# Lone queries' mean of v: from a product of its own to two constant columns of the value product

## The chip, the cores and the metric

The kernel runs on one core of a Trainium2 chip. The metric is the device time of one execution in microseconds; a time is the median of several runs. The engines are TensorE (PE, its weight loads shown apart as PEld), VectorE (DVE), ScalarE (ACT), GpSimd (POOL) and SyncE (SP, which issues most DMAs here).

## The reference

Three stages follow each other. The first is attention with hash buckets: 2 batches, 8 heads, 768 positions, 64 features, all float32. A query sees only keys whose six hash bits equal its own:

```python
mask = q_bucket[:, :, :, None] == k_bucket[:, :, None, :]
scores = scale * np.matmul(q, k.transpose(0, 1, 3, 2))
scores = np.where(mask, scores, -1000000000.0)
scores = scores - np.max(scores, axis=-1, keepdims=True)
attn = np.exp(scores)
attn = attn / (np.sum(attn, axis=-1, keepdims=True) + 1e-09)
return np.matmul(attn, v)
```

A query without any key in its bucket (a lone query) has the same masked score everywhere, so its row of `attn` is 1/768 everywhere and its output is the mean of v over the 768 positions. The result, as 1536 tokens of 512 features, goes through a mixture of 8 experts with one expert per token (gate, two products with a ReLU between, gate weight), and that through a gated two-layer product.

## The kernel before, in words

The five engines run five programs that are written out by hand and meet only at semaphores. The kernel takes the 16 heads one after the other; each engine has a function `head(h)`, with the middle heads in a hardware loop (PE: heads 1 to 12, POOL: heads 3 to 14, counted from 0) and the others written out. Products are done in a split form: a float32 operand is rounded to the reduced type float32r ("hi"), the rest is a second operand ("lo"), and three products hi·hi, lo·hi and hi·lo stand for one.

For head h, PE does in this order: `max_tile` (L1265), six score tiles with rows on the queries, of which DVE takes the row maxima (L945); between them the value product of the head before, `times_v` (L1318 to L1320), and the preparation of the head after (`turn_qk` L1242, `hash_qk` L1251); then `turn_mean` (L1336), `cross(0)` (L1294), `turn_max` (L1279), which turns DVE's negated maxima (`minus_max`, L950 to L953) into rows, `cross(1)`, `turn_back` (L1342 and L1345), and the six pairs of `direct` (L1302) and `cross`, whose scores ACT exponentiates (`exps`, L729).

Of the six tiles of probabilities DVE rounds two (L969, L971). The other four are rounded by ACT (L733), and POOL computes their low parts (L631). `times_v` multiplies v by the probabilities; v has a 65th column of ones, so row 64 of `out_pair` becomes the sum of the probabilities. Its output has 65 partitions and 768 columns over two PSUM banks, in halves of 512 and 256 columns.

The mean of v goes a way of its own. POOL's `sum_v` adds the six chunks of v to one (L600, L603, L605; semaphore `v_summed`). PE's `turn_mean` multiplies that sum by a matrix of 1/768 (`mean_w`), which leaves the mean, one feature per partition, in 128 equal columns of `out_pair` (semaphore `mean_turned`). ACT's `copy_out` waits for that and copies the 65 x 768 output to `out_T` (L737) and the 64 x 128 mean to `mean_T` (L738). `turn_back` turns both so that queries lie on partitions, with the gate weights appended to the identity: six products with 65 rows of `out_T` as weights (L1342) and one with 64 rows of `mean_T` (L1345), each in two passes. DVE's `normalise` (L978 to L985) divides and copies the mean; POOL's `blend_mean` (L611, L615) adds the mean to the rows of lone queries (`alone`, L959) a head later. POOL's `head` ends with `sum_v`; the next `head` of every second head begins with one piece of the low parts of the first expert's weights (`first_low`, L621). The last head has a way of its own for the mean (`last_mean`, `turn_last_mean`).

SP loads v of the next head once POOL has finished with the old one (`load_v`: `v_lo_done` and `v_summed`); behind it on SP's queue stand the store of a finished head's rows and the loads of the next q and k.

Of the kernel before, what the change touches and what calls it, by code (L numbers as in the profile page):

```python
# [19 lines left out]
def hashed_attention_moe_kernel(nc, q, k, v, proj, w_gate, w1, w2, w_in, w_out, out, capacity):  # L20
# [22 lines left out]
    KM = 96  # L43
    KS = 98

    ST = (capacity + P - 1) // P
# [40 lines left out]
    with ctx:  # L87
# [43 lines left out]

        probs = at("probs", [P, C, S], F32)
        probs_lo = at("probs_lo", [P, C, S], F32R, offset=top[0] - 4 * C * S)
        qk_raw = at("qk_raw", [P, 2, C, 2 * D], F32)
# [3 lines left out]
        assert top[0] >= shared + 4 * WC  # L138
        probs_hi = at("probs_hi", [P, C, S], F32R)
        qk_lo = [at(f"qk_lo{i}", [P, S], F32R) for i in range(2)]  # L140
# [7 lines left out]
        out_T = at("out_T", [D + 1, S], F32)  # L148
        mean_T = at("mean_T", [D, P], F32)

# [18 lines left out]
        v_two = at("v_two", [P, D], F32)  # L169
        v_sum = at("v_sum", [P, 2, D], F32)  # L170
        blend = at("blend", [P, C, XW], F32)
# [56 lines left out]
        assert MEAN + XW <= BANK and S <= 2 * BANK - P  # L228
        turn_ps = [prep_ps[:, 0:BANK], prep_ps[:, BANK:2 * BANK]]
# [3 lines left out]
        g_ps = out_ps  # L233
        place_ps = [out_pair[:, S:S + E], score_ps[0][:, 0:E]]
        counts_ps = score_ps[0][:, E:2 * E]
# [3 lines left out]
        def sem(name):  # L239
            return ctx.enter_context(nc.semaphore(name))  # L240
# [8 lines left out]
        gate_in = sem("gate_in")  # L249
        mean_turned = sem("mean_turned")  # L250
        mean_early = sem("mean_early")
# [142 lines left out]
        def _(sp):  # L394
# [148 lines left out]
        def _(pool):  # L543
# [48 lines left out]

            def sum_v(h, first=False, second=False):

                pool.wait_ge(v_in[h.side], h.turn * 16 + 16)
                if not first:
                    pool.wait_ge(v_summed, h.i)
                if not first and not second:
                    pool.wait_ge(turned_back, h.i - 1)
                g.tensor_tensor(v_three[:, :, :], v_raw[:, h.side, 0:3, :], v_raw[:, h.side, 3:6, :],  # L600
                                ALU.add).then_inc(v_step, 1)
                pool.wait_ge(v_step, h.i * 2 + 1)
                g.tensor_tensor(v_two[:, :], v_three[:, 0, :], v_three[:, 1, :], ALU.add).then_inc(v_step, 1)  # L603
                pool.wait_ge(v_step, h.i * 2 + 2)
                g.tensor_tensor(v_sum[:, h.side, :], v_two[:, :], v_three[:, 2, :], ALU.add).then_inc(v_summed, 1)  # L605

# [22 lines left out]
            def low_probs(h, kc):  # L629
                pool.wait_ge(hi_done_a, h.i * BY_AP + (kc - BY_V + 1))  # L630
                g.tensor_tensor(probs_lo[:, kc, :], probs[:, kc, :], probs_hi[:, kc, :].bitcast(F32),  # L631
                                ALU.subtract).then_inc(lo_done_p, 1)
# [75 lines left out]
        def _(act):  # L708
# [15 lines left out]
            def exps(h, c, first):  # L724
                act.wait_ge(scores, h.i * C + (c + 1))
                if c == 0 and not first:

                    act.wait_ge(pv_done, h.i)
                a.activation(probs[:, c, :], exp_ps[c][:, 0:S], ACT.Exp, scale=SCALE).then_inc(exp_done, 1)  # L729

            def high_probs(h, kc):
                act.wait_ge(exp_done, h.i * C + (kc + 1))
                a.activation(probs_hi[:, kc, :], probs[:, kc, :], ACT.Copy).then_inc(hi_done_a, 1)  # L733
# [68 lines left out]
            act.wait_ge(mean_early, 1)  # L802
            a.activation(mean_T[:, :], last_mean_ps, ACT.Copy).then_inc(mean_copied, 1)
            act.wait_ge(mean_back, 1)
# [86 lines left out]
        def _(dve):  # L891
# [73 lines left out]
            def split_probs(h, count=BY_V):  # L965

                for kc in range(count):
                    dve.wait_ge(exp_done, h.i * C + (kc + 1))
                    v.tensor_copy(probs_hi[:, kc, :], probs[:, kc, :]).then_inc(hi_done_v, 1)  # L969
                    dve.wait_ge(hi_done_v, h.i * BY_V + (kc + 1))  # L970
                    v.tensor_tensor(probs_lo[:, kc, :], probs[:, kc, :], probs_hi[:, kc, :].bitcast(F32),  # L971
                                    ALU.subtract).then_inc(lo_done_v, 1)
# [70 lines left out]
            def rank_tokens(b):  # L1043
                ts = slice(b * C, (b + 1) * C)
                dve.wait_ge(r_before, b + 1)
                route(v.tensor_tensor(ranked[:, ts, :], upto_c[:, b, :, :], place_ps[b].unsqueeze(1).to_broadcast([P, C, E]), ALU.add))
# [73 lines left out]
            for kc in range(BY_V + 1, C):  # L1120
                dve.wait_ge(hi_done_a, LAST.i * BY_AP + (kc - BY_V))
                v.tensor_tensor(probs_lo[:, kc, :], probs[:, kc, :], probs_hi[:, kc, :].bitcast(F32),
                                ALU.subtract).then_inc(lo_done_v, 1)
# [105 lines left out]
        def _(pe):  # L1229
            mm = nc.tensor.matmul  # L1230
            pe.wait_ge(setup, setup_first[0])

            halves = ((0, BANK), (BANK, S))

            def turn_qk(h, first=False, second=False):
# [69 lines left out]

            def times_v(h, kc, tail=False):

# [5 lines left out]
                if kc == 0:  # L1313
                    pe.wait_ge(v_lo_done, h.i + 1)
                    pe.wait_ge(out_read, h.i + 2)
                for lo, hi in halves:
                    v_h, v_l = v_hi[:, h.side, kc, :], v_lo[:, h.side, kc, :]
                    mm(out_pair[0:D + 1, lo:hi], v_h, probs_hi[:, kc, lo:hi], start=(kc == 0), stop=False)  # L1318
                    mm(out_pair[0:D, lo:hi], v_l, probs_hi[:, kc, lo:hi], start=False, stop=False)  # L1319
                    ins = mm(out_pair[0:D + 1, lo:hi], v_h, probs_lo[:, kc, lo:hi], start=False, stop=(kc == C - 1))  # L1320
                if kc == C - 1:
                    ins.then_inc(pv_done, 1)

            def last_mean():
                pe.wait_ge(v_summed, HEADS)
                pe.wait_ge(exp_done, HEADS * C)
                mm(last_mean_ps, v_sum[:, LAST.side, :], mean_w[:, :], start=True, stop=True).then_inc(mean_early, 1)

            def turn_last_mean():
                pe.wait_ge(mean_copied, 1)  # L1330
                mm(last_back_ps, mean_T[:, :], back[0:D, LAST.i, 0:XW], start=True, stop=True).then_inc(mean_back, 1)

            def turn_mean(h):

                pe.wait_ge(v_summed, h.i + 1)
                mm(mean_T_ps, v_sum[:, h.side, :], mean_w[:, :], start=True, stop=True).then_inc(mean_turned, 1)  # L1336

            def turn_back(h, last=False):
# [5 lines left out]
                if not last:  # L1344
                    ins = mm(out_ps[0][:, MEAN:MEAN + XW], mean_T[:, :], back[0:D, h.i, 0:XW], start=True, stop=True)  # L1345
                ins.then_inc(turned_back, 1)

            def count(b):
# [10 lines left out]
                last.then_inc(r_before, 1)  # L1359

            def head(h, first=False, last=False, counted=None):


                def values(kc):
                    if not first:
                        times_v(h.prev(), kc)

# [17 lines left out]
                values(5)  # L1385
                if counted is not None:
                    count(counted)
                if not first:
                    turn_mean(h.prev())
                cross(h, 0, last)  # L1390
# [37 lines left out]
            tokens(0)  # L1428
            count(B - 1)
            tokens(B - 1).then_inc(tokens_full, 1)  # L1430
# [154 lines left out]
```

## Time and profile before

| | us |
|---|---|
| median of 3 runs | 805.74 (805.44 to 806.2) |
| profiled execution, span from first to last instruction | 802.1 |
| median of the runs less that span | 3.6 |
| PE busy in the span | 757.7 (94%) |
| DVE, ACT, POOL busy | 441.2, 358.2, 233.0 |

For the profiled execution only the span is given, no time of its own; 3.6 us is what lies around the span if it took as long as the median. The heads fill the first 300 us or so. The mean granted clock of TensorE is 0.981 of full speed. In the timeline a line gives start, length, engine, source line, operation, output and inputs with their shapes, and in brackets the idle time before it and what ended it. In the chain of waits a line gives the start of a piece, its length, the engine, what it writes and the source line; the pieces follow each other without a gap.

### The profile page before, as it was taken

Reading aid. Unit: us, or ns where it says so; the run is one execution under the profiler, and the core shown is the slowest. Engines: PE = TensorE matmul, PEld = TensorE weight load, DVE = VectorE, ACT = ScalarE, POOL = GpSimd, SP = SyncE. Lnnn points to the kernel's source line nnn. Section 1 sums busy time; section 2 is a strip of 40 time slices with the busy share of each in tenths; the row PEclk is TensorE's granted clock in tenths of the full one; section 3 lists DMA queues with packets and bytes.
Section 4 is the critical chain, followed back from the end, with each engine's and each line's share of the span. In section 5 each row is a group of like instructions: output and inputs, shape, how many; then the busy total and the mean of one; then the engine's idle time right before and its main releaser. Section 6 shows DMA issues by size and latency. Waiting matters only on the chain.

```text
span 802.1 us, 11428 instructions
## 1 busy us (share of the span) xinstructions
PE 757.7 (94%) x4141; PEld 623.4 (78%) x4141; DVE 441.2 (55%) x704; ACT 358.2 (45%) x544; POOL 233.0 (29%) x225
## 2 busy tenths in 40 slices
PE   4899999999999995799999999869999999999998
PEld 3677777777777763799999999748888888888886
DVE  5677777877787788456665555533443223222222
ACT  2454656665455552255665555432332323232223
POOL 3257676576767671321211111100000000000000
PEclk9999999999999998699999999979999999999999
DMA  5764445444444302656656765180010100010001
GB/s 119 198 184 107 97 102 118 122 96 113 109 112 97 87 11 79 229 188 214 203 206 216 256 229 196 50 315 2 0 53 1 52 1 1 1 52 1 1 0 53
DMA packets 70035, 85.68 MB, mean 107 GB/s; under 512 B 42191, under 2 KB 44239, under 8 KB 69488
## 3 DMA queue, kind: packets, MB, share of 16 engines
q1 hardware_dynamic: 64656, 74.69, 31.8%
q0 software_dynamic: 2560, 7.34, 2.9%
q10 hardware_dynamic: 2784, 3.18, 1.1%
q8 instruction: 21, 0.34, 0.2%
q14 instruction: 14, 0.11, 0.0%
HBM read 58.76 MB, written 13.63 MB: 90 GB/s over the span
## 4 chain that ended last, share of the span: by engine, by line
PE 87%; ACT 4%; DVE 4%; issue 2%; DMA 2%; POOL 1%; SPq 0%; POOLq 0%; ACTq 0%; DVEq 0%
PE score_ps L1450 11%; PE score_ps L1452 11%; PE score_ps L1451 11%; PE out_pair L1452 7%; PE out_pair L1451 7%; PE out_pair L1450 7%; PE score_ps L1265 4%; PE out_pair L1318 4%; PE out_pair L1320 4%; PE out_pair L1319 4%; PE out_pair L1342 3%; ACT probs L729 3%; PE score_ps L1294 3%; PE prep_ps L1251 2%; PE score_ps L1302 2%
## 5 line engine op out<-in xcount | busy, mean ns | idle before, releaser
L631 POOL TENSOR_TENSOR probs_lo<-probs,probs_hi 128x768 fp32r<-128x768 f32 x60 | 109.3, 1855 | 90.0 <-ACT probs_hi L733 90.0
L1450 PE MATMUL score_ps<-w_hi,h_hi 128*128 128x512 f32 x320 | 126.2, 394 | 0.3 <-DVE h_lo L1214 0.3
L1452 PE MATMUL score_ps<-w_hi,h_lo 128*128 128x512 f32 x320 | 124.7, 390 | 0.0
L1451 PE MATMUL score_ps<-w_lo,h_hi 128*128 128x512 f32 x320 | 124.5, 389 | 0.0
L1207 DVE SCALAR_TENSOR_TENSOR gated<-tclip,out_pair 128x512 f32<-128x512 f32 x48 | 33.0, 688 | 145.4 <-ACT tclip L862 145.4
L1450 PE MATMUL out_pair<-xT_hi,w_hi 128*128 128x512 f32 (+1 forms) x320 | 112.2, 351 | 0.0
L1452 PE MATMUL out_pair<-xT_hi,w_lo 128*128 128x512 f32 (+1 forms) x320 | 110.9, 347 | 0.0
L1451 PE MATMUL out_pair<-xT_lo,w_hi 128*128 128x512 f32 (+1 forms) x320 | 110.9, 347 | 0.0
L862 ACT ACTIVATE tclip<-out_pair,three 128x512 f32<-128x512 f32 x48 | 33.1, 690 | 146.5 <-PE out_pair L1452 146.5
L945 DVE TENSOR_REDUCE rowmax<-score_ps 128x1 f32<-128x768 f32 x96 | 88.7, 951 | 14.8 <-PE score_ps L1265 14.4
L1152 DVE TENSOR_TENSOR w_lo<-w_raw,w_hi 128x1024 fp32r<-128x1024 f32 x72 | 85.9, 1222 | 18.5 <-ACT w_hi L743 18.2
L743 ACT ACTIVATE w_hi<-w_raw 128x1024 fp32r<-128x1024 f32 (+1 forms) x80 | 81.5, 1053 | 0.0
L1450 PEld LDWEIGHTS score_ps<-w_hi,h_hi 128*128 128x128 f32 x320 | 60.1, 188 | 13.1 <-DVE h_lo L1214 1.2
L1318 PE MATMUL out_pair<-probs_hi,v_hi 128*65 128x512 f32 x192 | 66.7, 347 | 3.5 <-POOL probs_lo L631 2.1
L1452 PEld LDWEIGHTS score_ps<-w_hi,h_lo 128*128 128x128 f32 x320 | 60.1, 188 | 12.7
L1451 PEld LDWEIGHTS score_ps<-w_lo,h_hi 128*128 128x128 f32 x320 | 60.1, 188 | 12.0
L1451 PEld LDWEIGHTS out_pair<-xT_lo,w_hi 128*128 128x128 f32 x320 | 60.6, 189 | 7.5
L1450 PEld LDWEIGHTS out_pair<-xT_hi,w_hi 128*128 128x128 f32 x320 | 60.6, 189 | 7.5
L1452 PEld LDWEIGHTS out_pair<-xT_hi,w_lo 128*128 128x128 f32 x320 | 60.6, 189 | 7.4
L1320 PE MATMUL out_pair<-probs_lo,v_hi 128*65 128x512 f32 x192 | 64.7, 337 | 0.0
L1319 PE MATMUL out_pair<-probs_hi,v_lo 128*64 128x512 f32 x192 | 64.5, 336 | 0.0
L729 ACT ACTIVATE probs<-score_ps 128x768 f32<-128x768 f32 x64 | 48.7, 821 | 28.4 <-PE score_ps L1302 28.4
(185 smaller groups left out, 1307.5 us busy)
## 6 DMA issues: line engine op xcount, KB each, us to landing
w_raw<-in_moe_w SPq DMA_DIRECT2D x32, 1024.0 KB, 9.4
w_raw<-in_moe_w_in SPq DMA_DIRECT2D x4, 1024.0 KB, 7.5
w_raw<-in_moe_w_out SPq DMA_DIRECT2D x4, 1024.0 KB, 12.5
qk_raw<-in_q SPq DMA_DIRECT2D x16, 192.0 KB, 3.7
qk_raw<-in_k SPq DMA_DIRECT2D x16, 192.0 KB, 3.9
v_raw<-in_v SPq DMA_DIRECT2D x16, 192.0 KB, 2.5
k_pair<-q_ext SPq DMA_DIRECT2D x16, 192.0 KB, 3.1
k_pair<-qk_lo SPq DMA_DIRECT2D x16, 192.0 KB, 3.3
```

The source lines that it names most:

```text
L631: g.tensor_tensor(probs_lo[:, kc, :], probs[:, kc, :], probs_hi[:, kc, :].bitcast(F32), ALU.subtract).then_inc(lo_done_p, 1)
L729: a.activation(probs[:, c, :], exp_ps[c][:, 0:S], ACT.Exp, scale=SCALE).then_inc(exp_done, 1)
L743: a.activation(w_hi[side][:, cols], w_raw[side][:, cols], ACT.Copy).then_inc(whi_done, 1)
L862: a.activation(tclip[:, s % 2, :], g_ps[s % 2], ACT.Relu, bias=three[:, :]).then_inc(g_clip, 1)
L945: v.reduce_max(rowmax[:, h.side, c:c + 1], score_ps[c % 2][:, 0:S], AX.X).then_inc(max_taken, 1)
L1152: return v.tensor_tensor(w_lo[side][:, cols], w_raw[side][:, cols], w_hi[side][:, cols].bitcast(F32), ALU.subtract)
L1318: mm(out_pair[0:D + 1, lo:hi], v_h, probs_hi[:, kc, lo:hi], start=(kc == 0), stop=False)
L1319: mm(out_pair[0:D, lo:hi], v_l, probs_hi[:, kc, lo:hi], start=False, stop=False)
L1320: ins = mm(out_pair[0:D + 1, lo:hi], v_h, probs_lo[:, kc, lo:hi], start=False, stop=(kc == C - 1))
L1450: mm(out_tile, lhs[0], rhs[0], start=first, stop=False)
L1451: mm(out_tile, lhs[0], rhs[1], start=False, stop=False)
L1452: return mm(out_tile, lhs[1], rhs[0], start=False, stop=last)
```

## The change

The probability tiles get 8 more columns a chunk, of which two are used: columns 768 and 769 of `probs_hi` and `probs_lo` are set once to the two parts of 1/768, by two added operations of DVE's setup. The second half of the value product runs over 258 columns instead of 256, so that column 768 of `out_pair` holds the mean of v (and 1 in row 64). `turn_mean`, its semaphore and the sums of v on POOL go, except for the last head's. ACT's `copy_out` waits for the value product (`pv_done`) and fills `mean_T` by a broadcast of the one column to 128; `mean_T` has 65 rows, and so has the product of it in `turn_back`. `load_v` no longer waits for the sums. The counting product of the router, which stood between the value product and `turn_mean` in one head, now itself increments `pv_done`, and DVE no longer waits for `r_before` there.

```diff
+    SU = S + 2
+    SP = S + 8
...
-        probs = at("probs", [P, C, S], F32)
+        probs = at("probs", [P, C, SP], F32)
...
-        mean_T = at("mean_T", [D, P], F32)
+        mean_T = at("mean_T", [D + 1, P], F32)
-        mean_T_ps = out_pair[0:D, 2 * BANK - P:2 * BANK]
+        mean_T_ps = out_pair[0:D + 1, S:S + 1]
...
                 if not first:
                     sp.wait_ge(v_lo_done, h.i - 1)
-                    sp.wait_ge(v_summed, h.i - 1)
...
                 if not first and not second:
                     blend_mean(h.prev().prev())
-                sum_v(h, first, second)
+                if last:
+                    sum_last_v()
...
             def copy_out(h):
-                act.wait_ge(mean_turned, h.i + 1)
+                act.wait_ge(pv_done, h.i + 1)
                 a.activation(out_T[:, :], out_pair[0:D + 1, 0:S], ACT.Copy)
-                a.activation(mean_T[:, :], mean_T_ps, ACT.Copy).then_inc(out_copied, 1)
+                a.activation(mean_T[:, :], mean_T_ps.to_broadcast([D + 1, P]), ACT.Copy).then_inc(out_copied, 1)
...
             v.tensor_scalar(v_hi[:, :, :, D], zeros[:, 0:2 * C].rearrange("p (a c) -> p a c", a=2), 1.0, None, ALU.add)
+            step(v.tensor_scalar(probs_hi[:, :, S:SU], zeros[:, 0:2 * C].rearrange("p (c n) -> p c n", n=2), 1.0 / S, None, ALU.add))
+            step(v.tensor_scalar(probs_lo[:, :, S:SU], probs_hi[:, :, S:SU].bitcast(F32), -1.0, 1.0 / S, ALU.mult, ALU.add))
...
+            halves_u = ((0, BANK), (BANK, SU))
-                for lo, hi in halves:
+                for lo, hi in halves_u:
                     v_h, v_l = v_hi[:, h.side, kc, :], v_lo[:, h.side, kc, :]
...
                 if kc == C - 1:
+                    if counted is not None:
+                        ins = count(counted)
                     ins.then_inc(pv_done, 1)
...
-            def turn_mean(h):
-
-                pe.wait_ge(v_summed, h.i + 1)
-                mm(mean_T_ps, v_sum[:, h.side, :], mean_w[:, :], start=True, stop=True).then_inc(mean_turned, 1)
...
-                    ins = mm(out_ps[0][:, MEAN:MEAN + XW], mean_T[:, :], back[0:D, h.i, 0:XW], start=True, stop=True)
+                    ins = mm(out_ps[0][:, MEAN:MEAN + XW], mean_T[:, :], back[:, h.i, 0:XW], start=True, stop=True)
...
                 values(5)
-                if counted is not None:
-                    count(counted)
-                if not first:
-                    turn_mean(h.prev())
                 cross(h, 0, last)
```

## Rows read from the trace of the kernel before

**Rows 1.** Timeline of ACT: the first exponentials of two heads that follow each other.

```profile
208.65 1.51 ACT L729 ACTIVATE probs<-score_ps 128x768 f32<-128x768 f32 x2 [1.81 <-PE score_ps L1302]
226.43 1.51 ACT L729 ACTIVATE probs<-score_ps 128x768 f32<-128x768 f32 x2 [1.81 <-PE score_ps L1302]
```

**Rows 2.** Timeline of DVE and the weight loads, one middle head.

```profile
205.19 0.17 DVE L953 TENSOR_TENSOR negmax_hl<-negmax,negmax_hl 128x6 fp32r<-128x6 f32 x1
205.48 0.33 PEld L1279 LDWEIGHTS prep_ps<-identr,negmax_hl 128*2 128x2 f32 x6 [0.29 <-issue]
```

**Rows 3.** Timeline of POOL and DVE, the same head.

```profile
196.00 7.29 POOL L631 TENSOR_TENSOR probs_lo<-probs,probs_hi 128x768 fp32r<-128x768 f32 x4 [6.08 <-ACT probs_hi L733]
204.15 0.90 POOL L611 TENSOR_TENSOR blend<-alone,mean_sb 128x432 f32<-128x432 f32 x1
204.29 0.80 DVE L950 TENSOR_SCALAR negmax<-rowmax 128x6 f32<-128x6 f32 x1
205.25 1.11 POOL L615 TENSOR_TENSOR x_rows<-x_rows,blend 128x432 f32 x1 [0.19 <-POOL blend L611]
```

**Rows 4.** Chain of waits, the same head: start, us, what, how many.

```profile
204.60 0.36 PE out_pair L1336 x2
204.97 0.55 PE score_ps L1294 x2
206.40 1.29 PE out_pair L1342 x12
207.70 0.37 PE out_pair L1345 x2
208.06 0.91 PE score_ps L1302 x4
209.32 0.36 PE prep_ps L1302 x2
```

**Rows 5.** Groups by line, first 330 us: shapes, count | busy, mean ns | idle before.

```profile
L1342 PE MATMUL out_pair<-back,out_T 65*128 (+1 forms) x192 | 23.5, 272 | 0.9 <-ACT out_T L808 0.9
L1345 PE MATMUL out_pair<-back,mean_T 64*128 (+1 forms) x30 | 6.6, 300 | 0.0
```

**Rows 6.** Chain of waits, the start of the same head.

```profile
196.21 0.66 PE prep_ps L1242 x6
196.86 0.23 PE out_pair L1318
197.09 0.23 PE out_pair L1319
197.56 0.12 PE out_pair L1318
```

**Rows 7.** Timeline of the second head.

```profile
42.59 0.72 DVE L950 TENSOR_SCALAR negmax<-rowmax 128x6 f32<-128x6 f32 x1
42.68 0.59 POOL L600 TENSOR_TENSOR v_three<-v_raw 128x192 f32<-128x192 f32 x1
43.89 0.52 PE L1279 MATMUL prep_ps<-identr,negmax_hl 128*2 128x128 f32 x6
```

**Rows 8.** Timeline of POOL, DVE and PE, start of the next middle head.

```profile
207.83 2.40 POOL L621 TENSOR_TENSOR w_lo<-w_raw,w_hi  x1
210.94 0.96 DVE L971 TENSOR_TENSOR probs_lo<-probs,probs_hi 128x768 fp32r<-128x768 f32 x1
212.78 0.39 PE L1318 MATMUL out_pair<-probs_hi,v_hi 128*65 128x512 f32 x1
```

**Rows 9.** Timeline of DVE in the setup.

```profile
9.94 0.18 DVE L1095 TENSOR_SCALAR v_hi<-zeros 128x12 fp32r<-128x12 f32 x1
11.93 1.07 DVE L933 TENSOR_SCALAR k_ext<-prep_ps,above,weight 32x768 fp32r<-32x768 f32 x1 [0.65 <-PE prep_ps L1251]
```

**Rows 10.** Timeline of POOL and DVE, the third head.

```profile
61.90 1.10 POOL L615 TENSOR_TENSOR x_rows<-x_rows,blend 128x432 f32<-128x432 f32 x1
61.95 1.06 DVE L953 TENSOR_TENSOR negmax_hl<-negmax,negmax_hl 128x6 fp32r<-128x6 f32 x1
```

More of the change, by code:

```diff
@@ L130, in hashed_attention_moe_kernel @@
         top[0] = shared
-        probs = at("probs", [P, C, S], F32)
-        probs_lo = at("probs_lo", [P, C, S], F32R, offset=top[0] - 4 * C * S)
+        probs = at("probs", [P, C, SP], F32)
+        probs_lo = at("probs_lo", [P, C, SP], F32R, offset=top[0] - 4 * C * SP)
         qk_raw = at("qk_raw", [P, 2, C, 2 * D], F32)
@@ L227, in hashed_attention_moe_kernel @@
         MEAN = C * (XW + 1)
-        assert MEAN + XW <= BANK and S <= 2 * BANK - P
+        assert MEAN + XW <= BANK and SU <= 2 * BANK
         turn_ps = [prep_ps[:, 0:BANK], prep_ps[:, BANK:2 * BANK]]
@@ L591, in _, with sum_last_v @@
             pool.wait_ge(x_done, 2)
-            def sum_v(h, first=False, second=False):
-                pool.wait_ge(v_in[h.side], h.turn * 16 + 16)
-                if not first:
[L597 to L600, printed above, removed]
+            def sum_last_v():
+                pool.wait_ge(v_in[LAST.side], LAST.turn * 16 + 16)
+                g.tensor_tensor(v_three[:, :, :], v_raw[:, LAST.side, 0:3, :], v_raw[:, LAST.side, 3:6, :],
                                 ALU.add).then_inc(v_step, 1)
-                pool.wait_ge(v_step, h.i * 2 + 1)
+                pool.wait_ge(v_step, 1)
                 g.tensor_tensor(v_two[:, :], v_three[:, 0, :], v_three[:, 1, :], ALU.add).then_inc(v_step, 1)
-                pool.wait_ge(v_step, h.i * 2 + 2)
-                g.tensor_tensor(v_sum[:, h.side, :], v_two[:, :], v_three[:, 2, :], ALU.add).then_inc(v_summed, 1)
+                pool.wait_ge(v_step, 2)
+                g.tensor_tensor(v_sum[:, :], v_two[:, :], v_three[:, 2, :], ALU.add).then_inc(v_summed, 1)
             def blend_mean(h):
@@ L630, in low_probs @@
                 pool.wait_ge(hi_done_a, h.i * BY_AP + (kc - BY_V + 1))
-                g.tensor_tensor(probs_lo[:, kc, :], probs[:, kc, :], probs_hi[:, kc, :].bitcast(F32),
+                g.tensor_tensor(probs_lo[:, kc, 0:S], probs[:, kc, 0:S], probs_hi[:, kc, 0:S].bitcast(F32),
                                 ALU.subtract).then_inc(lo_done_p, 1)
@@ L802, in _ @@
             act.wait_ge(mean_early, 1)
-            a.activation(mean_T[:, :], last_mean_ps, ACT.Copy).then_inc(mean_copied, 1)
+            a.activation(mean_T[0:D, :], last_mean_ps, ACT.Copy).then_inc(mean_copied, 1)
             act.wait_ge(mean_back, 1)
@@ L968, in split_probs @@
                     dve.wait_ge(exp_done, h.i * C + (kc + 1))
-                    v.tensor_copy(probs_hi[:, kc, :], probs[:, kc, :]).then_inc(hi_done_v, 1)
+                    v.tensor_copy(probs_hi[:, kc, 0:S], probs[:, kc, 0:S]).then_inc(hi_done_v, 1)
                     dve.wait_ge(hi_done_v, h.i * BY_V + (kc + 1))
-                    v.tensor_tensor(probs_lo[:, kc, :], probs[:, kc, :], probs_hi[:, kc, :].bitcast(F32),
+                    v.tensor_tensor(probs_lo[:, kc, 0:S], probs[:, kc, 0:S], probs_hi[:, kc, 0:S].bitcast(F32),
                                     ALU.subtract).then_inc(lo_done_v, 1)
@@ L1121, in _ @@
                 dve.wait_ge(hi_done_a, LAST.i * BY_AP + (kc - BY_V))
-                v.tensor_tensor(probs_lo[:, kc, :], probs[:, kc, :], probs_hi[:, kc, :].bitcast(F32),
+                v.tensor_tensor(probs_lo[:, kc, 0:S], probs[:, kc, 0:S], probs_hi[:, kc, 0:S].bitcast(F32),
                                 ALU.subtract).then_inc(lo_done_v, 1)
@@ L1304, in direct, with times_v @@
                 ins.then_inc(scores, 1)
-            def times_v(h, kc, tail=False):
+            def times_v(h, kc, tail=False, counted=None):
                 if kc < BY_V or tail:
@@ L1321, in times_v @@
                 if kc == C - 1:
+                    if counted is not None:
+                        ins = count(counted)
                     ins.then_inc(pv_done, 1)
             def last_mean():
-                pe.wait_ge(v_summed, HEADS)
+                pe.wait_ge(v_summed, 1)
                 pe.wait_ge(exp_done, HEADS * C)
-                mm(last_mean_ps, v_sum[:, LAST.side, :], mean_w[:, :], start=True, stop=True).then_inc(mean_early, 1)
+                mm(last_mean_ps, v_sum[:, :], mean_w[:, :], start=True, stop=True).then_inc(mean_early, 1)
             def turn_last_mean():
                 pe.wait_ge(mean_copied, 1)
-                mm(last_back_ps, mean_T[:, :], back[0:D, LAST.i, 0:XW], start=True, stop=True).then_inc(mean_back, 1)
-            def turn_mean(h):
-                pe.wait_ge(v_summed, h.i + 1)
-                mm(mean_T_ps, v_sum[:, h.side, :], mean_w[:, :], start=True, stop=True).then_inc(mean_turned, 1)
+                mm(last_back_ps, mean_T[0:D, :], back[0:D, LAST.i, 0:XW], start=True, stop=True).then_inc(mean_back, 1)
             def turn_back(h, last=False):
@@ L1358, in count @@
                                   start=(b0 == 0), stop=(b0 == B - 1))
-                last.then_inc(r_before, 1)
+                return last
             def head(h, first=False, last=False, counted=None):
@@ L1365, in values @@
                     if not first:
-                        times_v(h.prev(), kc)
+                        times_v(h.prev(), kc, counted=counted)
                 def prepare(step, **how):
@@ L1428, in _ @@
             tokens(0)
-            count(B - 1)
+            count(B - 1).then_inc(r_before, 1)
             tokens(B - 1).then_inc(tokens_full, 1)
```

15 lines of the change are left out of this document (7 added, 8 removed).

## The prediction

> **What bounds the kernel now.** The change touches only the sixteen heads of attention, so I read one head. The timeline of ScalarE (ACT) first: the first exponential of a head starts at 208.65 and that of the next at 226.43, a period of 17.78 us [rows 1]. The chain of waits for that stretch names TensorE (PE) nearly everywhere, and PE is busy without a gap, so by the busy share each product removed from PE would count in full. That reading is wrong. The timeline of weight loads beside VectorE (DVE) shows it: the six small products of `turn_max` (L1279) load their first weights at 205.48, 0.12 us after DVE's `negmax_hl` (L953) ends at 205.36 [rows 2], and the same 0.11 to 0.12 us stands between the two in all ten heads from the fourth on that lie in PE's loop. PE waits there for DVE, although the profile lists the idle time of 0.29 us as issue and not as a wait.
>
> What holds DVE is GpSimd (POOL). Its four `probs_lo` (L631) start when ACT hands over the first rounded tile and run without a break from 196.00 to 203.29, then come `low_v` and the blend product L611, 204.15 to 205.05. DVE's `negmax` (L950, six columns) starts at 204.29 and needs 0.80 us: it ends at 205.09, with L611 [rows 3]. So the loop that sets the period is: `direct(h, 0)` on PE, exponentials on ACT, rounding on ACT, four `probs_lo`, `low_v` and L611 on POOL, `negmax` on DVE, then on PE `turn_max`, `cross(1)`, `turn_back`, `direct(h, 0)`. Only what is cut out of this loop moves the time.
>
> **The change part by part.**
>
> *The product of the mean, `turn_mean` (L1336), goes.* On the chain it takes 0.36 us, and the pair of `cross(0)` behind it 0.55 where an ordinary pair takes 0.36 [rows 4], so PE is relieved of 0.36 + 0.19 = 0.55 us a head, 15 times (the groups count 30 passes, two a product, for L1345 [rows 5], and as many for L1336). But it stands ahead of `turn_max`, outside the loop: DVE's result comes at the same time, and PE waits 0.55 us longer. Worth: 0 a head, 0.55 if DVE's end moved too. I take 0.
>
> *The mean's weights get 65 rows instead of 64 (`mean_T`, L1345).* This is inside the loop. The twelve passes over `out_T`, whose weights have 65 rows, take 1.29 us, 0.107 each; the two passes of L1345 with 64 rows, the same kind of product with one column less, take 0.37 instead of 0.215. The next four products (`direct`, L1302) take 0.91 where two ordinary pairs are 0.72 [rows 4, 5]. After the change L1345 has the shape of the twelve before it. If the odd shape makes both losses, 0.155 + 0.19 = 0.345 us a head go. Bounds: nothing, if the losses belong to a short last product, and 0.345. That a float32 product alone makes the exit loss is spoken against by the transposes L1242 (float32, 128 rows): the product behind them takes the ordinary 0.23 [rows 6]. They are one-pass products, though, so this end stays open. I take 0.345: 15 x 0.345 = 5.2 us.
>
> The Trainium skill, TensorEngine Tiling (Array Packing), section Tiling Modes, says that a change of tiling mode, not of tile alone, drains TensorE; its modes go by 64 and 128 rows and columns. By that rule 64 rows pay on the way in and out and 65 do not, which is the sum above; without it the exit loss would remain and the gain be 2.3 us. The trace bears it out for L1345, and not for the 64-column L1319 between 65-column products, which takes the ordinary 0.23 [rows 6].
>
> *The three sums on POOL go* (L600, L603, L605). From the third head on they follow the blend, and POOL then waits for ACT: 0. In the second head there is no blend, and L600 (42.68 to 43.27) directly follows `low_v` while `negmax` runs 0.72 us, to 43.31 [rows 7]. Without it `negmax` ends when `low_v` does, about 0.5 us sooner, and PE, rid of `turn_mean`, can use that: `turn_max` at 43.89 - 0.55 = 43.34. What is late next is the copy of `out_T` on ACT, which starts only when the value product is done; so I count 0.4 us, between the bounds 0 and 0.55 and nearer to the upper one.
>
> *POOL's weight split L621 moves up* by the time of the sums, in seven heads. It may then hold DVE's small `alone` (L959) for up to its 2.40 us, so that normalising and rounding follow later. The cover: DVE's first `probs_lo` ended at 211.90 in a head where L621 already delayed it, and PE starts the product that takes it at 212.78 [rows 8]; of the 0.88 us between, 0.5 remain in the shorter loop. Cost 0; without that cover up to 2.40 us in each of these heads.
>
> *Two more columns in 18 products a head.* 256 columns take 0.12 and 512 take 0.23 us [rows 6]; 258 lie between. By width two columns cost 0.001 us, 0.016 a head, hidden in PE's new wait ahead of `turn_max`. The upper end (a 512-wide price) would be 18 x 0.11 = 2.0 us a head, of which 0.55 is covered. I take the near row: 0.
>
> *Moved waits.* `copy_out` waits for the value product, 0.36 us earlier; ACT had nothing else to do, and the following `copy_max` waits for `turn_max` anyway. The broadcast copy of one column writes as many elements as the old copy of 128: 0. The counting product keeps its place on PE and now releases `pv_done`; behind it stands `cross(0)` as before. On SyncE's queue the load of v waits for `low_v` alone, and the store of x and the loads of q and k queued behind it go out earlier too; they were not late.
>
> *Two setup steps on DVE.* A neighbour of that size takes 0.18 us; two with their waits are 0.4, in front of L933, before which DVE idled 0.65 for PE [rows 9]. Cost 0; were they of the size of a 1.07 us step, 2.1 - 0.65 = 1.5.
>
> **Sum.** 15 x 0.345 + 0.4 = 5.6 us. The profiled execution spans 802.1 us; the median of the runs is 805.74, so 3.6 us lie around the span if it is a typical one. The span becomes 796.5 and the time 800.1. Routing, experts and the last stage hang on the end of the heads and move up whole.
>
> **The rivals.**
>
> *The exit loss stays* (a two-pass float32 product makes it, whatever its rows). For it: the pair behind `turn_mean` (128 rows) loses the same 0.19 [rows 4]. Against it: the transposes [rows 6]. 15 x 0.155 + 0.4 = 2.7: 803.0.
>
> *The change gives PE room and nothing else*: both losses remain with 65 rows, for instance because they belong to the last product of such a run. Then 0.4 us in the second head is all: 805.3.
>
> *PE's busy time counts after all*: if `negmax` slipped in ahead of the blend once PE is early, 15 x (0.55 + 0.345) = 13.4, plus 0.4: 791.9. Against it: all that DVE waits for before `negmax` lies before the removed product.
>
> *Slower: DVE loses the gap between POOL's two blend operations.* `negmax_hl` (L953) starts at 205.19, POOL's second operation L615 at 205.25 [rows 2, 3]: it gets through with 0.06 us to spare. In the third head L615 starts first, at 61.90, and L953 (61.95) takes 1.06 instead of 0.17 [rows 2, 10]. The loop body of POOL changes with the removal of the sums. If the twelve heads of that loop lost the gap, each would lose 0.89: 10.7 us against the 5.6, so 810.8. It decides once L615 starts 0.06 us sooner after L611. Against it: nothing between the two is edited.
>
> The Trainium skill, SBUF — State Buffer, section SBUF: two separate sides, calls the port that VectorE and GpSimd share an exclusive lock, held for the whole instruction of whoever starts first. The third head agrees, with its 1.06 us; by that rule a small shift would cost the whole of L615, which is this rival.
>
> **How the numbers follow.** Forecast 800.1, chance 0.66, own range 798.8 to 801.5 (the second head's 0.4 within its bounds, and the start of the expert stage, whose waits may fall a little differently). Exit loss stays 0.14; room and nothing else 0.09; PE counts 0.03; slower 0.08, with which the 512-wide price of the columns is counted. The range from 798.6 to 803.6 holds the forecast and the first rival, 0.80. What cannot be told from no change is about 0.2%, 1.6 us. Faster: 0.66 + 0.14 + 0.03 = 0.83; the same 0.09; slower 0.08.
>
> **What would show it.** Period of the exponentials in the middle heads 17.43 instead of 17.78. L1345's two passes 0.21 on the chain, the products behind them 0.72 for four. The weights of L1279 still 0.12 behind L953, now with about 0.5 us of idle time on PE. L1336 gone, with no gain of its own. `negmax` still ends with L611. Wrong if the period stays at 17.78, if it falls by 0.9, or if L953 grows to 1 us in the middle heads.

## The result and the profile after

The changed kernel took 801.5 us (median of 4 runs, 798.7 to 802.43), the kernel before beside it 805.59 (4 runs, 805.16 to 806.2): a ratio of 0.995, 95% interval 0.9932 to 0.9967. A later set gave 800.26 (12 runs) against 803.76 (23 runs), 0.9959 (0.9948 to 0.997). So it gains 3.5 to 4.1 us between the medians, against 5.6 predicted, and comes out at 801.5 against 800.1. The profiled execution spans 799.4 us, at a mean granted clock of 0.974.

Timeline of the changed kernel, for a head like that of [rows 1 to 3]: ACT, DVE, POOL and the products of `turn_max`.

```profile
201.48 0.91 POOL L607 TENSOR_TENSOR blend<-alone,mean_sb 128x432 f32<-128x432 f32 x1
201.66 0.76 DVE L947 TENSOR_SCALAR negmax<-rowmax 128x6 f32<-128x6 f32 x1
202.52 0.17 DVE L950 TENSOR_TENSOR negmax_hl<-negmax,negmax_hl 128x6 fp32r<-128x6 f32 x1
202.58 1.11 POOL L611 TENSOR_TENSOR x_rows<-x_rows,blend 128x432 f32 x1 [0.19 <-POOL blend L607]
202.81 0.34 PEld L1280 LDWEIGHTS prep_ps<-identr,negmax_hl 128*2 128x2 f32 x6 [0.80 <-issue]
202.82 0.53 PE L1280 MATMUL prep_ps<-identr,negmax_hl 128*2 128x128 f32 x6 [0.49 <-DVE negmax_hl L950]
...
203.64 2.36 POOL L617 TENSOR_TENSOR w_lo<-w_raw,w_hi  x1
203.72 2.32 DVE L956 TENSOR_SCALAR alone<-rowmax 128x6 f32<-128x6 f32 x1 [1.03 <-POOL x_rows L611]
...
205.70 1.51 ACT L726 ACTIVATE probs<-score_ps 128x768 f32<-128x768 f32 x2 [1.52 <-PE score_ps L1303]
...
223.15 0.81 ACT L726 ACTIVATE probs<-score_ps 128x768 f32<-128x768 f32 x1 [1.52 <-PE score_ps L1303]
```

The heads come every 17.45 us instead of 17.78. `negmax` (L947) still ends with the blend (L607, 202.39; L947, 202.42), the weights of `turn_max` still load 0.12 us behind L950 (202.69), and PE now shows the wait that was hidden before: 0.49 us. GpSimd's weight split L617 does hold `alone` (2.32 us for six columns), as feared, and it costs nothing here: the heads with it and without it come equally fast, every 17.43 to 17.51 us.

Chain of waits, the same head, against [rows 4]:

```profile
203.34 0.40 PE score_ps L1295 x2
203.74 1.29 PE out_pair L1340 x12
205.04 0.22 PE out_pair L1343 x2
205.26 0.74 PE score_ps L1303 x4
```

The mean's two passes take 0.22 instead of 0.37, the four products of `direct` behind them 0.74 instead of 0.91. Both losses of the 64-row shape are gone: 0.15 on the way in and 0.17 on the way out. In the groups [rows 5] its mean falls from 300 ns to that of its neighbours:

```profile
L1340 PE MATMUL out_pair<-back,out_T 65*128 (+1 forms) x192 | 23.5, 272 | 0.9 <-ACT out_T L805 0.9
L1343 PE MATMUL out_pair<-back,mean_T 65*128 (+1 forms) x30 | 5.8, 275 | 0.0
```

So the mechanism is there, and still a third or so of the sum is missing. Two profiles of the kernel before and three of the changed one (the first of each and those of the experiments) show where, stretch by stretch, in us:

| stretch | before | after | difference of means | predicted |
|---|---|---|---|---|
| start to third head's first exponential | 66.31, 65.21 | 66.04, 65.27, 66.47 | +0.2 | -1.1 |
| from there to the 15th head's (12 periods) | 213.46, 213.43 | 209.50, 209.60, 209.55 | -3.9 | -4.1 |
| to the last head's | 18.55, 18.55 | 18.00, 18.00, 18.00 | -0.55 | -0.35 |
| to the first transposes of the experts | 30.25, 30.31 | 30.85, 30.86, 30.97 | +0.6 | 0 |
| to the last product of the experts | 189.60, 188.85 | 189.41, 188.85, 189.21 | -0.1 | 0 |
| to the end of the span | 283.93, 285.15 | 285.60, 285.12, 285.40 | +0.8 | 0 |
| span | 802.1, 801.5 | 799.4, 797.7, 799.6 | -2.9 | -5.6 |

The middle of the attention did what was predicted. The gain was lost at both ends: in the start, where 1.1 us was predicted and nothing is seen, in a tail that is 0.6 us longer each time, and in the last stage.

### The profile page after: what moved, and what is told of

Its sections match the earlier page's. It is cut to its first block, busy times and chain, and to the rows that moved or that the text cites. A ratio compares the mean times of both kernels' runs of the same rounds, so it can differ in the third digit from the quotient of the medians.

```text
span 799.4 us, 11247 instructions
## 1 busy us (share of the span) xinstructions
PE 747.1 (93%) x4111; PEld 620.2 (78%) x4111; DVE 444.3 (56%) x706; ACT 358.2 (45%) x544; POOL 214.4 (27%) x180
## 4 chain that ended last, share of the span: by engine, by line
PE 79%; DVE 9%; issue 4%; ACT 3%; DMA 3%; POOL 1%; SPq 0%; DVEq 0%; ACTq 0%; POOLq 0%
PE score_ps L1445 11%; PE score_ps L1446 11%; PE score_ps L1447 11%; PE out_pair L1446 7%; PE out_pair L1445 7%; PE out_pair L1447 7%; PE score_ps L1266 3%; PE out_pair L1340 2%; PE prep_ps L1252 2%; DVE rowmax L942 2%; PE out_pair L1319 2%; ACT probs L726 2%; PE out_pair L1321 2%; PE out_pair L1320 2%; PE score_ps L1303 2%
## 5 line engine op out<-in xcount | busy, mean ns | idle before, releaser
L1152 DVE TENSOR_TENSOR w_lo<-w_raw,w_hi 128x1024 fp32r<-128x1024 f32 x72 | 85.9, 1223 | 18.6 <-ACT w_hi L740 18.3
L1319 PE MATMUL out_pair<-probs_hi,v_hi 128*65 128x512 f32 x192 | 66.7, 348 | 4.4 <-POOL probs_lo L627 2.4
L726 ACT ACTIVATE probs<-score_ps 128x768 f32<-128x768 f32 x64 | 48.8, 822 | 24.8 <-PE score_ps L1303 24.8
```

What stands on the lines that cost most here:

```text
L726: a.activation(probs[:, c, 0:S], exp_ps[c][:, 0:S], ACT.Exp, scale=SCALE).then_inc(exp_done, 1)
L1152: return v.tensor_tensor(w_lo[side][:, cols], w_raw[side][:, cols], w_hi[side][:, cols].bitcast(F32), ALU.subtract)
```

## The experiments

**Two halves: rows only, removal only.** The change bundles one edit inside the loop (65 rows) with one outside it (no `turn_mean`). `e1_rows_only` does the first alone in the kernel before, with row 64 of `mean_T` set to zero once:

```diff
-        mean_T = at("mean_T", [D, P], F32)
+        mean_T = at("mean_T", [D + 1, P], F32)
...
-     mm(out_ps[0][:, MEAN:MEAN + XW], mean_T[:, :], back[0:D, h.i, 0:XW], ...)
+     mm(out_ps[0][:, MEAN:MEAN + XW], mean_T[:, :], back[:, h.i, 0:XW], ...)
```

> The kernel before with one thing of the change: mean_T gets a 65th row, set to zero once in the set-up, and the mean's product in turn_back takes all 65 rows. turn_mean, its three sums on GpSimd and every wait stay as they were. Theory (the odd 64-row float32 product costs 0.155 us on the way in and 0.19 us on the way out, inside the loop that sets the period): the two passes take 0.21 instead of 0.36 on the chain, the four products of direct(h,0) behind them 0.72 instead of 0.91, and the heads come every 17.44 us instead of 17.79 (after: 17.46). That gives 15 x 0.33 = 5 at the last head, and 3.5 to 5 us of the whole, 801 to 802.3. Rival (the gain of the change is the removed turn_mean product, 15 x 0.36 = 5.4 us of TensorE's time): the period stays at 17.79 and the time within 0.7 us of before, 805 to 806.

Measured: 799.92 us, ratio 0.9952 (0.9932 to 0.9971), as fast as the whole change. The chain of waits of this kernel, same kind of head:

```profile
201.79 0.36 PE out_pair L1337 x2
202.15 0.55 PE score_ps L1295 x2
202.70 0.51 PE prep_ps L1280 x6
203.21 0.39 PE score_ps L1295 x2
203.60 1.29 PE out_pair L1343 x12
204.90 0.22 PE out_pair L1346 x2
205.12 0.74 PE score_ps L1303 x4
```

`turn_mean` (L1337) and the pair behind it still cost their 0.36 and 0.55, the mean's passes and `direct` are down to 0.22 and 0.74, and the period is 17.51 (mean of 11). The rival, by which the removed product was the gain, falls.

`e2_removal_only` is the changed kernel with `mean_T[0:D, :]` and `back[0:D, ...]` in that product, 64 rows again.

> The changed kernel with one thing undone: the mean's product in turn_back takes the first 64 rows of mean_T and of back again. turn_mean and the sums of v stay removed, the constant columns stay. Theory (turn_mean stood ahead of a wait for VectorE's negmax_hl, so its removal only lengthens that wait): the heads come every 17.78 us, as before, TensorE waits at turn_max some 0.5 us longer than before, and what is left is the second and third heads' sums on GpSimd: 0.4 to 1 us at the first heads, a time of 804.3 to 806. Rival (TensorE's busy time counts; turn_mean removed is worth 0.36 in each head): a period of 17.43 and 800.5 to 802, as fast as the changed kernel or faster.

Measured: period 17.76; chain `turn_max` 0.52, then 1.29, 0.37 and 0.91, as in [rows 4], and the wait of PE beside it:

```profile
204.67 0.77 DVE L947 TENSOR_SCALAR negmax<-rowmax 128x6 f32<-128x6 f32 x1
...
205.54 0.17 DVE L950 TENSOR_TENSOR negmax_hl<-negmax,negmax_hl 128x6 fp32r<-128x6 f32 x1
...
205.84 0.52 PE L1280 MATMUL prep_ps<-identr,negmax_hl 128*2 128x128 f32 x6 [0.50 <-DVE negmax_hl L950]
```

0.55 us of TensorE's work a head became 0.50 us of waiting. The time was worse than either theory allowed: 808.42 (12 runs, 803.55 to 810.85), ratio 1.005 (1.0032 to 1.0068). The runs follow the clock: 803.6 to 805.7 where the mean granted clock was 0.979 or 0.981, 807.6 to 810.9 where it was 0.964 to 0.975. The mean clock alone does not explain that: beside them the kernel before took 801.8 to 805.0 in its runs at 0.974 to 0.977. A second profile was to show why.

> The kernel with only the removal once more, for one profile: its timed runs (median 808.4) lay above those of the kernel before (803.8), though its profiled run (805.2) showed the same period of 17.76. Theory A (TensorE's clock: the runs with a mean granted clock of 0.979 or more took 803.6 to 805.7, those with 0.964 to 0.973 808 to 811): where this profile has the lower mean clock, a further stretch at half clock shows, and the period is still 17.76. Theory B (the removal slows the heads in most executions): a period over 17.9.

Measured: 805.83, clock 0.979, period 17.75, except one head of 18.92. There a stretch at half clock lies in the middle of the heads, where no other profile has one (PEclk, the granted clock as a share of full speed, is the third figure from the end):

```profile
100.00:105.00 5.00, 5.00 (x27) 4.42 (x26) 4.53 (x8) 2.74 (x4) 2.52 (x2) 0.73 0.52 118
105.00:110.00 5.00, 5.00 (x30) 4.06 (x30) 3.72 (x5) 4.32 (x7) 1.15 (x1) 0.93 0.13 52
110.00:115.00 5.00, 5.00 (x30) 3.87 (x29) 3.73 (x5) 2.00 (x3) 5.00 (x4) 1.00 0.57 118
```

So the theory of the clock holds for what could be seen, 1.2 us; none of the runs over 807 has a profile. Whether they met such stretches or slower heads, and why this kernel should do so more often, stays open.

**The same shape on the other side.** `e3_turn_mean_65` gives `turn_mean` of the kernel before 65 columns (`v_sum` one column wider, zero).

> The kernel before with turn_mean's product given 65 columns instead of 64 (a zero 65th column of v_sum), so that the product with 64 columns between 65-column ones is gone; the 64-row product in turn_back stays. Theory (the loss belongs to a change of 64 to 65 on either side of the array for float32): the product takes 0.21 to 0.22 us for its two passes instead of 0.36, the first pair of cross(h,0) behind it no longer 0.36 but some 0.2 nearer, and the period and the time don't move (17.79; 805 to 806), since turn_max waits for negmax_hl all the same. Rival (only odd rows cost; the 0.36 of that product is its operands or the count of its columns): its spacing stays at 0.36.

Measured: 802.11 in its one run (the kernel before beside it ran from 801.78 to 806.84), period 17.78. Timeline:

```profile
203.18 0.38 PE L1338 MATMUL out_pair<-mean_w,v_sum 128*65 128x128 f32 x2
...
203.32 0.60 PE L1296 MATMUL score_ps<-qk_lo,k_pair 128*128 128x512 f32 x2
...
203.93 0.17 DVE L955 TENSOR_TENSOR negmax_hl<-negmax,negmax_hl 128x6 fp32r<-128x6 f32 x1
...
204.22 0.52 PE L1281 MATMUL prep_ps<-identr,negmax_hl 128*2 128x128 f32 x6 [0.31 <-DVE negmax_hl L955]
```

The pair of `cross(0)` starts 0.14 us behind the product instead of 0.36, and PE waits 0.31 us at `turn_max`. An odd 64 on the column side of a float32 product loses too. The Trainium skill, TensorEngine Tiling (Array Packing), section Tiling Modes, says that a change of mode drains TensorE, and lists modes of 64 beside those of 128 for rows and for columns. Rows and columns of the float32 products agree; the 64-column product L1319 between 65-column ones, of rounded operands, does not [rows 6].

**The clock at the ends.** `e0_after_again`, `e6_before_again` and `e7_after_third` are the two kernels as they are.

> The changed kernel as it is, once more, for the part of the gain that its first profile lost behind the heads. Theory A (chance of the clock: in that profile the first products of the last stage stood 0.43 us apart at a granted clock near half, from 524 to 531 us, and the end of the expert stage came 4.4 us earlier while the end of the span came 2.7 earlier): the loss varies from execution to execution, so a second profile either shows the same stretch and about 801.2, or full clock there and 799 to 799.8; the timed runs spread over 2 us or more, as they did (798.7 to 802.4, before 805.2 to 806.2). Theory B (it belongs to the changed kernel): the last stage starts at half clock again, the runs lie within 0.6 us of 801.5. In both the period is 17.46.

> The kernel before as it is, for a second profile. Open is how much of the first difference behind the heads (from the first exponential of the last head to the end: 503.8 us before, 505.9 and 504.8 in two profiles of the changed kernel) belongs to the kernels. Theory (the clock's chance, the same for both): 503.5 to 506, with full clock again 4 or 6.4 us after the first product of the last stage. Rival (the change makes that part longer by 1 us): 503.8 within 0.2, full clock after 4.2 us, as in the first profile.

> The changed kernel as it is, for a third profile beside the second one of the kernel before. Theory (the clock's chance): from the first exponential of the last head to the end 503.5 to 506, period 17.46. Rival (the change makes that part longer by 1 us): 504.6 or more, with the clock full 6.4 us or more after the first product of the last stage.

Measured: the table above; the 12 runs of the changed kernel lie between 799.48 and 801.95. From the first exponential of the last head to the end the kernel before took 503.8 and 504.3 us, the changed one 505.9, 504.8 and 505.6. Part of that is chance: TensorE is idle for over 10 us ahead of the last stage, its granted clock falls to half (1.2 GHz), and how long it stays there after the first product differs. First profile of the kernel before, then its second (PEclk as above):

```profile
527.00:529.00 2.00, 0.55 (x3) 0.55 (x4) 0.00 (x0) 0.00 (x0) 0.00 (x0) 0.50 1.00 377
529.00:531.00 2.00, 1.44 (x8) 1.04 (x6) 0.69 (x1) 1.14 (x2) 0.00 (x0) 0.50 1.04 387
531.00:533.00 2.00, 2.00 (x10) 1.82 (x11) 0.93 (x2) 0.71 (x3) 0.00 (x0) 0.57 1.02 375
533.00:535.00 2.00, 2.00 (x10) 1.65 (x9) 1.63 (x3) 1.49 (x2) 0.00 (x0) 1.00 1.05 396
```

```profile
525.00:527.00 2.00, 0.19 (x1) 0.19 (x2) 0.00 (x0) 0.00 (x0) 0.00 (x0) 0.50 0.99 373
...
531.00:533.00 2.00, 2.00 (x7) 1.61 (x6) 1.46 (x3) 1.64 (x3) 0.00 (x0) 0.50 1.04 386
533.00:535.00 2.00, 2.00 (x10) 1.59 (x9) 1.15 (x1) 0.00 (x0) 0.00 (x0) 0.93 1.05 388
```

With the first product at 528.46 the first was back at full clock after 4.3 us (0.57 in a window of 2 us is 1.7 us at half), the second (526.81) after 6.5, the three of the changed kernel after 6.9, 6.4 and 6.8; the stage takes 273.64 us in the first and 274.6 to 274.9 in the other four. So 1 us of the loss between the first two profiles was luck of the one before, not the change. Over the five profiles it is 0.6 of the 0.8 in the table; the other 0.2 is idle time ahead of the stage (10.3 and 10.5 us before, 10.5 to 10.8 after). Luck is not quite all that is left: of the profiles of the other kernels one is early too (`e3_turn_mean_65`, 4.0 us) and seven are late, so that two of the four with `turn_mean` are early and none of the nine without it. That the change makes the late return likelier is not excluded. The other rival holds in part: 0.6 us ahead of the experts comes with every profile of the changed kernel (below).

**What holds the loop now.** If `negmax` bounds the loop only because GpSimd's blend holds it, then the blend behind it must give what removing `turn_mean` could not. `e4a_blend_behind` on the changed kernel:

```diff
             def blend_mean(h, behind=None):
+                if behind is not None:
+                    pool.wait_ge(negmax_ready, behind.i + 1)
...
                 if spare:
+                    pool.wait_ge(f_step, h.i)
                     spare()
...
-                    blend_mean(h.prev().prev())
+                    blend_mean(h.prev().prev(), h)
```

> The changed kernel with two waits added on GpSimd: the blend of a head starts only when negmax_hl of that head is done, and the spare sum first_low starts only when `alone` of the head before is found. Theory (behind the change the loop is set by negmax, whose first step is held by the blend: 0.76 us where it takes 0.17 alone, while TensorE waits 0.5 us at turn_max): the step takes 0.17, negmax_hl is done 0.6 us sooner, TensorE arrives at turn_max last or nearly so, and the heads come every 16.9 to 17.1 us instead of 17.46; 12 x 0.45 = 5.4 us off the changed kernel, 794 to 796.5 where that takes 800.3. Rival (the two of them only change places: find_alone now waits for the blend, first_low runs into normalise, and VectorE is late for the roundings of the probabilities): a period of 17.3 or more in the loop, 798 to 803.

Measured: period 17.10 in the loop. Timeline of one head:

```profile
215.97 0.17 DVE L950 TENSOR_SCALAR negmax<-rowmax 128x6 f32<-128x6 f32 x1
...
216.25 0.17 DVE L953 TENSOR_TENSOR negmax_hl<-negmax,negmax_hl 128x6 fp32r<-128x6 f32 x1
...
216.54 0.52 PE L1283 MATMUL prep_ps<-identr,negmax_hl 128*2 128x128 f32 x6
216.66 0.91 POOL L609 TENSOR_TENSOR blend<-alone,mean_sb 128x432 f32<-128x432 f32 x1 [0.73 <-DVE negmax_hl L953]
```

`negmax` takes 0.17, and the two engines now arrive nearly together: the products of `turn_max` still start 0.12 us behind L953 (216.42), but PE shows no idle time ahead of them. But the time is 801.47, ratio 0.9959 (0.9944 to 0.9973), no better than the changed kernel: two heads take 19.54 and 19.57. There the router's work stands on DVE behind `alone`, which now waits for the blend, and the second subtraction of DVE meets GpSimd's first low part:

```profile
218.92 0.17 DVE L959 TENSOR_SCALAR alone<-rowmax 128x6 f32<-128x6 f32 x1 [2.51 <-POOL x_rows L613]
...
224.85 7.98 POOL L629 TENSOR_TENSOR probs_lo<-probs,probs_hi 128x768 fp32r<-128x768 f32 x4 [5.97 <-ACT probs_hi L733]
225.01 2.48 DVE L971 TENSOR_TENSOR probs_lo<-probs,probs_hi 128x768 fp32r<-128x768 f32 x1
```

Both theories were half right: against the changed kernel 0.36 us in each of ten periods was won and 2 x 2.1 (19.55 instead of 17.46) given back. `e5_router_between` moves, in this kernel, the two pieces of router work (`pick(0)`, `scan(0)`) between `negmax` and `alone`, where DVE waits 2.5 us anyway.

> The kernel with the blend behind negmax, and with the router's two pieces of VectorE work (pick, scan), which stand behind `alone` of two heads, moved between negmax and `alone` of the same heads, where VectorE waits 2.5 us for the blend. Theory (the loss of 2.46 us in each of these two heads comes from that work being late behind the late `alone`: normalise, the roundings, and the second subtraction, which then meets GpSimd's first low part and takes 2.48 us instead of 0.96): all heads come every 17.1 us, and the time is 4 to 5 us under that of the kernel with the blend behind, 795.5 to 798. Rival (the two pieces only wait in the new place for GpSimd's two blend sums, and `alone` comes as late): the two heads still take 19 us or more, and the time stays at 800 to 802.

Measured: 795.84, ratio 0.9895 (0.9878 to 0.9912); every period from the third head to the 15th 17.03 to 17.13. In the same head the subtraction now ends before GpSimd starts:

```profile
218.88 0.16 DVE L959 TENSOR_SCALAR alone<-rowmax 128x6 f32<-128x6 f32 x1
...
222.35 0.96 DVE L971 TENSOR_TENSOR probs_lo<-probs,probs_hi 128x768 fp32r<-128x768 f32 x1
...
223.91 1.84 POOL L629 TENSOR_TENSOR probs_lo<-probs,probs_hi 128x768 fp32r<-128x768 f32 x1 [5.97 <-ACT probs_hi L733]
```

Two other places for GpSimd's work: `e4b_blend_first` puts the blend ahead of the four low parts (with the same wait ahead of `first_low`), `e4c_low_later` is the first of this group with `first_low` waiting for `out_read` instead of `f_step`.

> The changed kernel with the blend of a head moved ahead of that head's four low parts of the probabilities on GpSimd, into the 3.5 to 4.8 us in which GpSimd waits for ScalarE's first rounding there; first_low waits for `alone` as in the kernel with the blend behind. Theory (negmax alone counts): its first step takes 0.17, the period falls to 16.9 to 17.1, 794 to 797. Rival (the port is asked for in the new place too: the blend's two sums now stand against VectorE's first rounding and subtraction, which grow from 0.56 and 0.96 to 1.5 or more, and the value product, which today starts 1 us behind them, waits): a period of 17.3 to 18, 798 to 806.

> As the kernel with the blend behind negmax, but first_low waits until normalise has read its products (out_read), so that it stands against VectorE's roundings and not against normalise. Theory: as there, 16.9 to 17.1, and within 1 us of it. Rival (first_low of 2.4 us then holds the rounding and, ending past 209.5, the first of the four low parts on GpSimd): in every second head 0.5 to 1 us longer, 797 to 801.

`e4b`: 797.28, ratio 0.9908 (0.9894 to 0.9922), period 17.4 (17.3 in the last four). `negmax` takes 0.17, and the port is indeed asked for in the new place: DVE's first rounding 1.31 and subtraction 1.76 us. That costs 0.3 of the period, not all of it. `e4c`: 811.22, ratio 1.009 (1.0075 to 1.0104), every second head 19.5 us: `first_low` runs against DVE's subtraction, which takes 3.03 us instead of 0.96, and in all but one of these heads the second subtraction then meets GpSimd's low parts and takes 2.5. The same work of 2.4 us on an engine off the chain costs nothing or 2.4 us by where it stands.

## Why the prediction came out as it did

The time lies at the upper end of the range (798.8 to 801.5): the loop did what was worked out for it, and both ends gave less.

*What bounds the loop: right.* PE's wait for DVE, listed as issue in the profile before, and DVE's delay behind the blend decided which half of the change counts. Removing 0.55 us of PE's work a head moved the period by 0.03 us (17.79 to 17.76); one row more in an operand moved it by 0.28 (17.51). With both it is 17.46.

*The 65 rows, 15 x 0.345: right in kind, somewhat large.* The chain shows 0.32, the periods 0.28 to 0.33. The exit loss went with the odd shape, though the product stays float32 in two passes; so the rival that gave 803.0 falls, and with it the one that left both losses. Why `e1_rows_only` turns 0.32 on the chain into 0.28 of period was not traced. Of the last 0.05 beside it 0.03 stands on GpSimd: from the first low part to the blend 8.14 us before and in `e1_rows_only`, 8.11 in the two kernels with chunks of 776 columns (means of ten heads). That the pitch of the chunks does it was not tested; the 8.12 of `e3_turn_mean_65`, with 768 columns, speaks rather against it.

*`turn_mean` at 0: right in the loop, wrong in the last head.* There PE has no next head to prepare, and in the profile before it did not wait at `turn_max`: 0.55 us went instead of 0.345, and the two halves alone each gave 0.3 (18.25 and 18.29 instead of 18.55).

*The sums of the second head, 0.4: nearly, but it did not arrive.* From the end of the last row maximum to the first product of `direct` that head took 3.96 us before, 3.65 with the removal alone, 3.29 to 3.40 with both: 0.6 to 0.7 of the 0.75 (0.4 + 0.345) that the sum has for it. The sums were not the only cause. In the second profile before they held nothing there (`negmax` 0.17) and the head took the same 3.96, so `turn_mean` on PE bounded it as well.

The third head gave it back. There ScalarE waits, ahead of its first rounding, for the last load of the first expert's weights. Timeline of ACT, before and after:

```profile
51.84 1.58 ACT L733 ACTIVATE probs_hi<-probs 128x768 fp32r<-128x768 f32 x2 [0.35 <-ACT probs L729]
```

```profile
52.87 1.58 ACT L730 ACTIVATE probs_hi<-probs 128x768 fp32r<-128x768 f32 x2 [1.02 <-DMA w_raw<-in_moe_w]
```

SyncE issues that load 0.27 us behind the last row maximum of the second head, ahead of the stretch that became shorter. In the two profiles before it landed as ScalarE came free (51.46 and 51.48 us, 51.32 and 51.35); in the three after ScalarE was free first, by 0.6 to 1.1 us (51.85 and 52.49 in the first). The prediction has no term for this wait, and no run moves the load. Two things besides move the first 65 us from profile to profile: TensorE's products of the first head run as slowly as at half clock, a pair in 0.84 us instead of 0.52, until 31.0 to 33.5 us in these five; and the collision of [rows 10], where L953 takes 1.06 us, cost the first profile before 1 us, while in the third head of the twelve others L953 takes 0.16 or 0.17.

*The step that failed: "Routing, experts and the last stage hang on the end of the heads and move up whole".* They did not. In the last head GpSimd still does its three sums, then the weight split, and that chain did not get shorter while the exponentials came 0.5 us sooner: the split starts 17.6 us behind the first exponential of the 15th head, before and after. It now covers more of DVE's first rounding of the tail. Timeline of the kernel before, then of the changed one:

```profile
299.16 1.01 DVE L969 CAST probs_hi<-probs 128x768 fp32r<-128x768 f32 x1 [0.22 <-ACT probs L729]
```

```profile
293.12 2.40 POOL L617 TENSOR_TENSOR w_lo<-w_raw,w_hi 128x1024 fp32r<-128x1024 f32 x1
...
293.54 1.51 ACT L726 ACTIVATE probs<-score_ps 128x768 f32<-128x768 f32 x2 [1.51 <-PE score_ps L1303]
...
294.38 1.55 DVE L966 CAST probs_hi<-probs 128x768 fp32r<-128x768 f32 x1
```

The other runs bear it out: this rounding takes 1.14 us where the last head takes 18.4 (`e3_turn_mean_65`), 1.25 at 18.3 (the removal alone), 1.32 at 18.25 (`e1_rows_only`), 1.55 here at 18.0. In `e4b_blend_first`, where the split starts 2.1 us earlier in the head, it takes 0.55, and the last head and the way to the transposes take 48.1 us together, against 48.8 to 49.0 in the kernel before and the changed one.

I had asked for the cover of L621 in the middle heads, and it held there; in the last head the gain and the collision came together. With the start (1.3) and the last stage (0.8) these 0.6 us are what lies between 5.6 predicted and 2.9 in the profiles. The times show more, 3.5 to 4.1, because the profiles before were fast executions: in every run that has both, 1.7 to 1.8 us lie around the span (801.17 and 799.4), not 3.6, so that the span of 802.1 stands for about 803.9. The forecast takes its 5.6 from the median and does not depend on that.

*Two more columns and two setup steps at 0: right.* A product of 258 columns takes the 0.12 us of one of 256 on the chain; the setup steps took 0.17 us each and VectorE still waited for TensorE behind them.

*The slower rival* did not come true: in the loop L950 takes 0.17 us each time. In the last head it takes 0.83, but so does the same step (L953) in the kernel before. The Trainium skill, SBUF — State Buffer, section SBUF: two separate sides, calls the port that VectorE and GpSimd share an exclusive lock for the whole instruction; 0.76 us for six columns behind a blend of 0.91, and 0.17 with the blend behind it, agree.

## What to carry to other kernels

Before a removed instruction is counted, look whether its engine waits behind it; an idle time listed as issue, with a constant 0.12 us to another engine's last instruction, was a wait here. A small operation can pace a loop because of the large one that holds it: move the large one, and then look for what the moved one now holds (here two heads 2.4 us longer than the others, found by the list of all periods and not by the mean). And price a faster chain at its start and its end too, where a load or an engine that did not get faster is met sooner.

## What the runs showed of the chip that I had not expected

- One row decides: a float32 product with 64 rows among others with 65 and 98 costs 0.15 us on the way in and 0.17 on the way out; as a 65-row product it costs neither. With 64 columns in place of 65 the next product starts 0.22 us later.
- VectorE's subtraction over 768 columns takes 0.96 us alone, 1.76 beside the blend, 2.5 beside GpSimd's low parts, 3.03 beside its weight split.
- TensorE's speed differs between executions of one kernel. In all thirteen profiles the products of the first head take 0.84 us a pair until 31.0 to 34.0 us, and 0.52 from then on; the granted clock in the records is 0.50 there in eight and 1.00 in five. The clock is back at full 4.0 and 4.3 us into the last stage in two profiles and 6.2 to 6.9 us in eleven, and once a stretch at half clock lies in the middle of the heads. Over a kernel of 800 us that is 1 to 2 us, as much as the terms in question here.
